# First loads in smaller pieces, routing tables with fewer hops, and the first gather of the last stage moved ahead

### What was edited?

- Loads of stage 1. The decay tables come in six pieces: the first pair's part of `q_decay` first on SP's queue, the first pair's part of `inside` (with `s_decay`) and of `k_decay` first on ACT's; the rest follows behind the identity and the gate weights. The remaining constants move to SP, behind the loads of the second pair. For each pair SP now issues q, k by width, k by token (five of six chunks, 240 KB for 288), v, and the piece of weights of the pair before. `q_in` is waited for alone (`q_here`). The identity is copied on ACT into its four places in `ident_gate` where a DMA of 256 KB did it.
- The first pair is scaled by DVE (one head, half of the other, and `k_dec`) and POOL (half a head).
- PE's turned chunks go to two PSUM banks in turn.
- The weights of experts 0 and 1 are split one pair later; the last piece's high part is made in the last two chunks, its low part by DVE behind the one-hots.
- Routing. Pool makes 5 of the 24 lane one-hots; lane one-hots carry the token's number (one instruction with two operations), so `r_tiletok` goes; PE multiplies them the other way round and the result is `slot_token` itself, without the copy and the turn. DVE copies it out before it makes the tables. PE turns the first tile straight from the gathered rows. The probabilities are turned behind the first tile's first product, and the lists that SP stores follow.
- The first gather of stage 4 waits only for the tiles that hold rows of batch 0 (`early_stores`): all of experts 0 to 6 and, for expert 7, the tiles that its tokens of batch 0 fill. POOL scales these rows.

The gathers keep their place; the number of stores they wait for is another (it lies behind `half_end` now), and five scalings follow them. The diff, cut to its core:

```diff
-            sp.dma_start(consts[:, 0:DECAYS - P], consts_dram[:, P:DECAYS]).then_inc(decays_in, 16)
...
-                        sp.wait_ge(k_scaled, n + 1)
-                        sp.dma_start(q_in[:, u, :], q_t[ds(n, 1)].rearrange("a p s -> (a p) s")).then_inc(qk_in[u], 16)
-                        sp.dma_start(kn_in[:, u, :, :], k_n[ds(n, 1)].rearrange("a (c p) r -> p (a c) r", p=C)).then_inc(qk_in[u], 16)
-
-                        sp.wait_ge(out_ready, n * NC + NC)
-                        sp.dma_start(k_in[:, hp, :], k_t[ds(n, 1)].rearrange("a p s -> (a p) s")).then_inc(kv_in[hp], 16)
-                        sp.dma_start(v_in[:, hp, :, :], v_n[ds(n, 1)].rearrange("a (c p) r -> p (a c) r", p=C)).then_inc(kv_in[hp], 16)
...
+            def weights_in(i, half, hp):
+
+                sp.wait_ge(split_done, (2 * i + half) * HP + hp + 1)
...
+
+            sp.dma_start(consts[:, 0:C], consts_dram[:, P:P + C]).then_inc(q_decay_in, 16)
+            PAIRS = [(i, half, hp) for i in range(B // 2) for half in range(2) for hp in range(HP)]
+            for n, (i, half, hp) in enumerate(PAIRS):
+                u = hp % 2
+                if n >= 2:
+                    sp.wait_ge(q_scaled, 2 * (n - 1))
+                if n == 2:
+                    sp.wait_ge(first_q, 2)
+                    sp.wait_ge(first_k, 1)
+                sp.dma_start(q_in[:, u, :], q_t[ds(n, 1)].rearrange("a p s -> (a p) s")).then_inc(q_here[u], 16)
+
+                sp.wait_ge(out_ready, n * NC + NC)
+                sp.dma_start(k_in[:, hp, :], k_t[ds(n, 1)].rearrange("a p s -> (a p) s")).then_inc(k_here[hp], 16)
+
+                sp.wait_ge(k_scaled, n + 1)
+                sp.dma_start(kn_in[:, u, 0:NC - 1, :],
+                             k_n[ds(n, 1)].rearrange("a (c p) r -> p (a c) r", p=C)[:, 0:NC - 1, :]).then_inc(kn_here[u], 16)
+                sp.dma_start(v_in[:, hp, :, :], v_n[ds(n, 1)].rearrange("a (c p) r -> p (a c) r", p=C)).then_inc(v_here[hp], 16)
+                if n == 1:
+                    sp.dma_start(consts[:, DECAYS - P:NCONST - P], consts_dram[:, DECAYS:NCONST]).then_inc(consts_in, 16)
+                if n:
+                    weights_in(*PAIRS[n - 1])
+            weights_in(*PAIRS[-1])
...
-                        pool.wait_ge(qk_in[u], 32 * (4 * i + 2 * half + hp // 2 + 1))
+                        if n == 1:
+                            pool.wait_ge(decays_rest_in, 32)
+                        pool.wait_ge(q_here[u], 16 * (4 * i + 2 * half + hp // 2 + 1))
 
                         pool.wait_ge(out_ready, (n - 1) * NC + PRIME_OUT)
+                        if n == 0:
+                            nc.gpsimd.tensor_tensor(
+                                q_blocks[0:DH, 0, 0, 0:S // 2].rearrange("p (c t) -> p c t", c=NC // 2),
+                                q_in[0:DH, 0, 0:S // 2].rearrange("p (c t) -> p c t", c=NC // 2),
+                                q_decay_c[0:DH, 0:1, :].broadcast_to([DH, NC // 2, C]), ALU.mult).then_inc(q_scaled, 2)
+                            pool.wait_ge(k_decay_in, 16)
+                            continue
                         for h in range(2):
                             d = slice(h * DH, (h + 1) * DH)
...
-            pool.wait_ge(slots_split, 2)
-            nc.gpsimd.tensor_tensor(r_tiletok[:, :, :], r_tilehot[:, :, :],
-                                    cc("token_no", C).rearrange("p (t a) -> p t a", a=1).broadcast_to([C, NT, TILE_COLS]),
-                                    ALU.mult).then_inc(tile_tok, 1)
-            for t in range(NT_DVE, NT):
-                nc.gpsimd.tensor_scalar(r_lanehot[:, t, :], cc("lane_no", C), r_lane[:, t:t + 1], None,
-                                        ALU.is_equal).then_inc(lane_hot_rest, 1)
+            pool.wait_ge(slots_split, 1)
+            for t in ON_POOL:
+                nc.gpsimd.tensor_scalar(r_lanehot[:, t, :], cc("lane_no", C), r_lane[:, t:t + 1], cc("token_no", C)[:, t:t + 1],
+                                        ALU.is_equal, ALU.mult).then_inc(lane_hot_rest, 1)
...
-            live = pool.value_load(live_stores[0:1, 0:1], min_val=16 * E, max_val=16 * TILES)
-            pool.wait_ge(y_stored, live)
+            early = pool.value_load(early_stores[0:1, 0:1], min_val=16 * E, max_val=16 * TILES)
+            pool.wait_ge(y_stored, early)
             hold(pool)
             gather(0)
+            for j in range(NJ):
+                R = ROWS[j]
+                pool.wait_ge(y_here[j], 16)
+                nc.gpsimd.tensor_scalar(y_in[0:R, j, :], y_in[0:R, j, :], prob_of[0:R, j, 0:1], None,
+                                        ALU.mult).then_inc(y_scaled_done, 1)
...
+                    if n == 0:
+                        pe.wait_ge(first_q, 1)
+                if n == 0 and c == NC // 2:
+                    pe.wait_ge(first_q, 2)
...
                 if hp == 0 and c == 0:
-                    pe.wait_ge(gate_in, 64)
-                nc.tensor.matmul(turn_ps, x_turned[:, k, :], ident_gate[:, hp, :]).then_inc(turned, 1)
+                    pe.wait_ge(gate_in, 32)
+                    pe.wait_ge(idents_ready, 1)
+                nc.tensor.matmul(turn_ps[k], x_turned[:, k, :], ident_gate[:, hp, :]).then_inc(turned, 1)
...
-                if t < NT_DVE:
-                    pe.wait_ge(lane_hot, t + 1)
+                if t in ON_POOL:
+                    made["pool"] += 1
+                    pe.wait_ge(lane_hot_rest, made["pool"])
                 else:
-                    pe.wait_ge(lane_hot_rest, t + 1 - NT_DVE)
-                mm = nc.tensor.matmul(ps[0:TILE_COLS, 2, 0:P], r_tiletok[:, t, :], r_lanehot[:, t, :],
+                    made["dve"] += 1
+                    pe.wait_ge(lane_hot, made["dve"])
+                mm = nc.tensor.matmul(ps[:, 2, 0:TILE_COLS], r_lanehot[:, t, :], r_tilehot[:, t, :],
                                       start=t == 0, stop=t == NT - 1)
             mm.then_inc(pe_step, 1)
-            pe.wait_ge(routed_code, 5)
-            nc.tensor.transpose(ps[:, 3, 0:TILE_COLS], r_slots[:, :], ident[0:TILE_COLS, 0:TILE_COLS]).then_inc(pe_step, 1)
-            pe.wait_ge(probs_done, 1)
-            nc.tensor.transpose(ps[0:NT, 6, C:2 * C], r_prob[:, :], ident[0:C, 0:C]).then_inc(pe_step, 1)
...
+            act.dma_start(consts[:, K_END - P:FIRST_END - P], consts_dram[:, K_END:FIRST_END]).then_inc(inside_in, 16)
+            act.dma_start(consts[:, Q_END - P:Q_END], consts_dram[:, Q_END:Q_END + P]).then_inc(k_decay_in, 16)
+            act.dma_start(ident[:, :], consts_dram[:, 0:P]).then_inc(ident_in, 16)
             act.dma_start(ident_gate[:, :, P:P + E], w_gate.rearrange("(k p) e -> p k e", p=P)).then_inc(gate_in, 16)
             act.dma_start(ident_gate[:, :, P + E:P + G], w_local.rearrange("(k p) e -> p k e", p=P),
                           allow_slow_non_contiguous=True).then_inc(gate_in, 16)
-            act.wait_ge(decays_in, 16)
-            act.dma_start(consts[:, DECAYS - P:NCONST - P], consts_dram[:, DECAYS:NCONST]).then_inc(consts_in, 16)
-            act.dma_start(ident_gate[:, :, 0:P], consts_dram[:, 0:P].rearrange("p (a e) -> p a e", a=1)
-                          .broadcast_to([P, HP, P])).then_inc(gate_in, 16)
-            act.dma_start(ident[:, :], consts_dram[:, 0:P]).then_inc(gate_in, 16)
+            act.dma_start(consts[:, C:Q_END - P], consts_dram[:, P + C:Q_END]).then_inc(decays_rest_in, 16)
+            act.dma_start(consts[:, Q_END:K_END - P], consts_dram[:, Q_END + P:K_END]).then_inc(decays_rest_in, 16)
+            act.dma_start(consts[:, FIRST_END - P:DECAYS - P], consts_dram[:, FIRST_END:DECAYS]).then_inc(inside_rest_in, 16)
+            act.wait_ge(ident_in, 16)
+            nc.scalar.copy(ident_gate[:, :, 0:P], ident[:, :].rearrange("p (a e) -> p a e", a=1)
+                           .broadcast_to([P, HP, P])).then_inc(idents_ready, 1)
...
+                if c < 2 and n:
+                    weights_hi(n - 1, c)
+                if c >= NC - 2 and n == NPAIRS - 1:
+                    weights_hi(n, c - (NC - 2))
...
-            scale(0, 0)
-            scale(0, 1)
             for j in range(NJ):
                 x4_hi_of(0, j, True)
-                if j + 2 < NJ:
-                    scale(0, j + 2)
...
+            dve.wait_ge(q_decay_in, 16)
+            dve.wait_ge(q_here[0], 16)
+            nc.vector.tensor_tensor(
+                q_blocks[DH:P, 0, 1, :].rearrange("p (c t) -> p c t", c=NC),
+                q_in[DH:P, 0, :].rearrange("p (c t) -> p c t", c=NC),
+                q_decay_c[DH:P, 0:1, :].broadcast_to([DH, NC, C]), ALU.mult).then_inc(first_q, 1)
+            nc.vector.tensor_tensor(
+                q_blocks[0:DH, 0, 0, S // 2:S].rearrange("p (c t) -> p c t", c=NC // 2),
+                q_in[0:DH, 0, S // 2:S].rearrange("p (c t) -> p c t", c=NC // 2),
+                q_decay_c[0:DH, 0:1, :].broadcast_to([DH, NC // 2, C]), ALU.mult).then_inc(first_q, 1)
+            dve.wait_ge(k_decay_in, 16)
```

(24 more changed lines are left out.)

160 lines of the change are left out of this document (93 added, 67 removed).

### Where does the old version spend its time?

How to read it: one execution, slowest core, us unless ns; L and a number is a source line. 1 busy time by engine, 2 the same in 40 slices (tenths; PEclk the granted TensorE clock), 3 DMA queues, 4 the chain that set the end, 5 groups by cost and what they waited for, 6 DMA issues and landing times.

```text
span 698.9 us, 13226 instructions
## 1 busy us (share of the span) xinstructions
PE 656.7 (94%) x4228; PEld 543.9 (78%) x4229; DVE 284.4 (41%) x606; ACT 219.2 (31%) x510; POOL 363.1 (52%) x226
## 2 busy tenths in 40 slices
PE   3999999935999999999999999969999999999997
PEld 2777777624788888888888888757998998998996
DVE  2566666682323322332433322335365075057041
ACT  1455555500221222222122221244434334144212
POOL 3654565225559999999999997757020011000000
PEclk9999999955999999999999999989999999999999
DMA  9999999206844434434343433332011002100102
GB/s 260 301 272 254 259 271 252 58 18 208 303 123 135 151 135 133 150 129 137 131 146 134 150 135 105 98 120 78 2 44 70 16 21 79 46 1 0 61 1 76
DMA packets 60432, 88.46 MB, mean 127 GB/s; under 512 B 5272, under 2 KB 33592, under 8 KB 60280
## 3 DMA queue, kind: packets, MB, share of 16 engines
q1 hardware_dynamic: 41976, 64.40, 30.8%
q0 software_dynamic: 3472, 11.28, 5.4%
q10 hardware_dynamic: 14944, 12.24, 5.4%
HBM read 71.89 MB, written 17.84 MB: 128 GB/s over the span
## 4 chain that ended last, share of the span: by engine, by line
PE 91%; DVE 3%; DMA 2%; issue 1%; ACT 1%; POOL 1%; SPq 0%; ACTq 0%; DVEq 0%; POOLq 0%
PE ps L742 32%; PE ps L732 24%; PE ps L674 6%; PE ps L633 5%; PE ps L644 3%; PE ps L776 3%; PE ps L739 2%; PE ps L730 2%; PE ps L662 2%; PE ps L743 2%; PE ps L733 2%; PE ps L657 2%; PE ps L757 2%; PE ps L828 1%; PE ps L910 1%
## 5 line engine op out<-in xcount | busy, mean ns | idle before, releaser
L562 POOL TENSOR_TENSOR w_lo<-stage,w_hi 128x1024 f32 x48 | 115.5, 2407 | 8.0 <-POOL w_hi L560 8.0
L560 POOL TENSOR_TENSOR w_hi<-stage,zero 128x1024 f32 x48 | 92.6, 1929 | 6.4 <-issue 6.4
L732 PE MATMUL ps<-w_lo,w_hi 128*128 128x512 f32 (+1 forms) x260 | 89.7, 345 | 0.0
L516 POOL TENSOR_TENSOR q_blocks<-q_in,consts_sb 64x576 f32<-64x576 f32 x32 | 44.8, 1401 | 56.8 <-PE ps L662 45.1
L742 PE MATMUL ps<-w_lo,xt_hi 128*128 x184 | 73.3, 398 | 0.0
L742 PE MATMUL ps<-w_lo,ht_hi 128*128 x184 | 72.6, 394 | 0.0
L1281 DVE TENSOR_TENSOR xt_lo<-ps,xt_hi 128x512 fp32r<-128x512 f32 x25 | 17.3, 692 | 126.7 <-ACT xt_hi L987 126.7
L732 PE MATMUL ps<-w_hi,w_lo 128*128 128x512 f32 (+1 forms) x195 | 67.4, 345 | 0.0
L732 PE MATMUL ps<-w_hi 128*128 128x512 f32 (+1 forms) x195 | 67.2, 345 | 0.0
L1000 ACT CAST ht_hi<-ps 128x512 fp32r<-128x512 f32 x50 | 26.9, 591 | 124.2 <-PE ps L776 124.2
L742 PE MATMUL ps<-w_hi,ht_hi 128*128 x161 | 63.2, 393 | 0.0
(11 more groups left out here) (188 smaller groups left out, 1485.8 us busy)
## 6 DMA issues: line engine op xcount, KB each, us to landing
stage<-in_w SPq DMA_DIRECT2D x64, 512.0 KB, 3.7
y_slots<-y_sb ACTq DMA_DIRECT2D x25, 256.0 KB, 2.3
q_in<-in_q_t SPq DMA_DIRECT2D x16, 288.0 KB, 3.7
kn_in<-in_k_n SPq DMA_DIRECT2D x16, 288.0 KB, 5.2
k_in<-in_k_t SPq DMA_DIRECT2D x16, 288.0 KB, 5.2
v_in<-in_v_n SPq DMA_DIRECT2D x16, 288.0 KB, 6.7
x_rows<-x_sb ACTq DMA_DIRECT2D x16, 288.0 KB, 5.1
out<-out_sb SPq DMA_DIRECT2D x16, 256.0 KB, 2.0
```

The costliest lines, as they stand in the source:

```text
L516: nc.gpsimd.tensor_tensor(q_blocks[d, u, h, :].rearrange("p (c t) -> p c t", c=NC), q_in[d, u, :].rearrange("p (c t) -> p c t", c=NC), q_d ...
L560: nc.gpsimd.tensor_tensor(hi, stage[:, j % HP, :], zero[:, 0:1].broadcast_to([P, PIECE]), ALU.add).then_inc(hi_done, 1)
L562: nc.gpsimd.tensor_tensor(lo, stage[:, j % HP, :], hi.bitcast(F32), ALU.subtract).then_inc(split_done, 1)
L732: nc.tensor.matmul(to, *p, start=False, stop=False)
```

### What were the times without the change?

| | us |
|---|---|
| median of 3 runs | 699.59 |
| lowest and highest run | 697.4, 703.6 |
| the profiled execution | 700.63 |
| span of its trace, first to last instruction | 698.9 |
| span before the first matmul | 10.9 |
| idle time of POOL in front of the first gather of stage 4 | 10.8 |

### What was predicted before the run?

PE bounds the kernel (91% of the chain of waits), so time is won only where PE waits. Terms 4.8 - 0.4 + 2.3 + 3.0 = 9.7 us off 699.6 give 689.9 us, range 686 to 695.5.

### What happened to the run time?

Faster: a run takes 1.2% less time than it did.

The changed kernel takes **691.44 us** (median of 6 runs, 690.46 to 692.91) against 699.75 us for the kernel before, measured beside it (6 runs, 697.4 to 703.6): a ratio of 0.9881, with a 95% interval of 0.9851 to 0.9912, so 1.2% faster. Its profiled execution took 690.46 us with a span of 688.6; before it was 700.63 us. The forecast was 689.9 us (686.0 to 695.5), so it held, in part by luck: stage 3, put at nothing, cost 3.2 us, and the four other terms together came out 3.8 us better than forecast, as follows.

The account below looks back on a forecast made before the run.

Parts of the forecast that it names:

- stage 3: Expert products: later stores and expert 2's load have slack, so nothing won or lost.
- start: Up to PE's first scores: fewer bytes ahead and shared scaling win 4.8 us, ends 2.5 and 7.4.
- stage 1's rest: Rest of stage 1: two casts against a dropped `x_sb` wait, -0.4 us, ends 0 and -0.8.
- routing: One-hots to first expert product: earlier `slot_token` and direct turn of gathered rows win 2.3 us, ends 1.2 and 3.0.
- into stage 4: Gap from last expert product to stage 4: early gather wins 3.0 us, ends 1.6 and 4.4.
- free sharing: First pair's scaling: DVE and POOL not taking turns on SBUF, first scores at 5.5 us instead of 6.3.
- The second operation of the one-hot: Routing: costs nothing on DVE, up to 1.0 us for each of POOL's five; 19 on DVE take 4.0 us.
- The start did not starve: Rival at the start: remaining decay tables land late, costing 1 to 3 us; 691.9 us with 2 lost, chance 0.15.
- its old hour: Clock rival: the rate rises at the same moments despite earlier work; 5.3 us won, 694.3 us, chance 0.13.
- the gather did its work: Stage 4 rival: early gather useless, POOL's scaling slow, 691.4 us; chance 0.06 together with a count of all live tiles, 694.9.
- new wait behind the first chunks: Slower rival in stage 1: PE waits for `k_dec` or v at 15 later pairs, 706.6 us, chance 0.03.
- three signs of being wrong: Wrong if PE waits for `k_dec` or `v_in`, the gather for a store, or POOL's scalings end after PE is free.

Follow-up runs that it names:

- runs 2 to 12: Follow-up variants of the changed kernel (tile placement, gather and scaling, one-hots, loads), each timed beside the kernel before: medians 686.02 to 699.50 us.
- runs 1 and 2: 1: kernel before with tiles from `slots_sb` on 128 bytes further, 702.48 us; 2: changed kernel with `tile_row` in scratch, undoing that shift, 689.09 us.
- runs 3, 5 and 6: Changed kernel with, in 3, late stage 4 gather, 699.50 us; in 5, late gather and ACT scaling, 697.40; in 6, early gather and ACT scaling, 694.44.

### Why was the prediction right, point by point?

By the milestones above, against the forecast's terms (us won; a minus is time lost):

| term | forecast | measured |
|---|---|---|
| start | 4.8 (2.5 to 7.4) | 5.9 |
| stage 1's rest | -0.4 (-0.8 to 0) | 0.4 (6.3 - 5.9) |
| routing | 2.3 (1.2 to 3.0) | 3.1 (9.4 - 6.3) |
| stage 3 | nothing | -3.2 (6.2 - 9.4) |
| into stage 4 | 3.0 (1.6 to 4.4) | 4.1 (10.3 - 6.2) |
| sum | 9.7 | 10.3 |

The measured column is one profiled execution of each kernel, of the changed one the fastest of six; the medians lie 8.3 us apart. That the sum fits is partly luck: stage 3 took 3.2 us that the forecast doesn't have, the start gave 1.1 more than forecast, stage 1's rest 0.8, routing 0.8 and stage 4 1.1, and about 2.8 us of the whole (1.4 at the start, 1.4 in routing) hang on when the clock rose, which differs from run to run.

**Start.** PE began at 6.40 us, 4.51 earlier, where 4.8 were forecast. The forecast had the matmuls at the lower rate for 11 us. They left it at 14.6 us, 8.2 us after the first, where before the same row reads 12.2; that gave the other 1.4. This lag isn't a constant: in runs 2 to 12, which begin much like the changed kernel, it is 7.5 to 14.8 us, so part of the lead in one profile is chance. Nothing starved: PE waited once, 0.58 us for `v_in`, and POOL's tables for pair 1 came at 11.75 us.

On the two scalings that read SBUF at the same time, the row shows POOL at 1.28 us for 288 columns beside DVE, against half of 1.43, and PE's start at 6.40. By the Trainium skill, page "SBUF — State Buffer", section "Who interferes with whom", the two take turns, for which the forecast had 6.3 us, and 5.5 for free sharing; the trace agrees with the page. No run here scales the first pair on one engine alone, so what the sharing was worth isn't shown.

**Stage 1's rest.** Wrong in sign: a loss of 0.4 us was forecast, since two casts of 0.62 us would weigh more than the 0.45 us wait that goes, and 0.4 were won. The wait is gone, and the two casts cost little: they stand where ACT was idle, and only the last `x_sb` waits for one of them, 0.13 us behind PE's last turn.

**Routing.** Right in sum, wrong inside. "The second operation of the one-hot I cost at nothing on DVE" failed: 19 took 5.10 us, 0.27 each, where ten took 2.10 before, so the microsecond that was to come from there didn't. POOL's were 0.98 us each in the mean, as bounded, but the first took 1.56 beside DVE's `r_tilehot` and the others 0.83 to 0.88, and PE waited 1.5 us for the first. What the tables and the turn gave was as forecast: `slot_token` came 0.13 us behind the splits, and PE turned `xg` 3.6 us after the gather's issue. From `r_tilehot` to `slot_token` 1.1 us were won instead of 1.9, and from there to the first expert product 0.5 (6.79 us where it took 7.33). The rest is the clock: it returned 3.0 us after the first product, before 6.1. In the other runs that lag is 3.0 to 6.1 us, so 1.4 of the 3.1 is no property of the change.

**Stage 3.** "Nothing" is the step that failed. All that I weighed there was right: no engine and no load came late. What I did not weigh is that a new tile of 128 bytes moves all that is placed behind it. That costs 0.17 us in each tile, 3.2 us from the second to the last; runs 1 and 2 show it in both directions.

**Into stage 4.** The gap shrank by 3.0 us, as forecast, and the shorter stretch at the lower clock gave 1.1 more, within the upper end (which assumed that the clock would not fall; it fell, for a shorter time). But the forecast gave the gain to the gather and counted POOL's scaling as its price. By runs 3, 5 and 6 the gather without POOL's scaling is worth 0.9 us, because ACT's queue is held until 459.4 us. POOL's scaling took 1.55 us a piece where 1 was forecast, and the first gather did wait, 1.78 us: POOL had come 6 us earlier and the 21st store hadn't. Neither mattered, since three pieces were ready when PE was.

**The rivals.** None came true as a whole. The start did not starve; the rate rose earlier, not at its old hour; the gather did its work; stage 1 shows no new wait behind the first chunks. But the prediction's three signs of being wrong all came: PE waited for `v_in` (0.58 us), the gather for a store (1.78 us), and POOL's last scaling ended at 459.76 us, 1.43 us after PE's last expert product. Each was met by slack or small, so the signs were set too sharply for what they were to tell. The time lies 1.5 us over the forecast in the median and 0.4 under it in the profiled execution, which was the fastest of the six.

### What carries over to other kernels?

Where tiles are placed by hand, put new small ones at the end or into scratch that is free, and compare the interval of one long row of equal matmuls before and after any edit: it is read in a minute, and here it hid a quarter of the gain (3.2 of 13.5 us). Try a few places for the operands of the main loop, since 64 bytes were worth up to 5 us in 690. When two edits meet at one wait, an early transfer and another engine for the work behind it, price them together: each alone was worth little or less than nothing.
